# Order of guard tiles, turned maxima and rests in the first three heads, and of the bank copies in the second MLP

**Profile.** One profiled execution on the slowest core, in us unless ns is written; L12 is line 12 of the kernel. 1 busy time (PEld: TensorE's weight loads), 2 busy tenths in 40 slices (PEclk: granted clock), 3 DMA queues, 4 the chain that ended last, 5 costly groups with the idle time before them and its releaser, 6 DMA issues.

```text
span 792.8 us, 13200 instructions
## 1 busy us (share of the span) xinstructions
PE 783.7 (99%) x4363; PEld 738.5 (93%) x4364; DVE 558.0 (70%) x964; ACT 490.3 (62%) x854; POOL 295.2 (37%) x330
## 2 busy tenths in 40 slices
PE   8999999999999999999999999999999999999998
PEld 5888999999999999999999999998998998998896
DVE  6778878878875555543543454388888888898886
ACT  4766778778787111111211144489999999999996
POOL 7876888898883895000000046540000000000000
PEclk9999999999999999999999999999999999999999
DMA  8645474464422342000000034400001001001001
GB/s 220 179 119 142 108 196 125 126 179 124 122 62 74 101 120 68 1 0 0 0 0 0 0 94 145 133 28 1 1 1 40 0 0 40 0 0 40 1 1 40
DMA packets 30310, 52.15 MB, mean 66 GB/s; under 512 B 9181, under 2 KB 11322, under 8 KB 30266
## 3 DMA queue, kind: packets, MB, share of 16 engines
q1 hardware_dynamic: 30266, 51.59, 22.7%
HBM read 29.40 MB, written 3.19 MB: 41 GB/s over the span
## 4 chain that ended last, share of the span: by engine, by line
PE 85%; DVE 8%; ACT 5%; issue 1%; ACTq 0%; DVEq 0%
PE ps L213 29%; PE ps L1270 16%; PE ps L1284 13%; PE ps L772 4%; PE ps L805 4%; PE ps L818 4%; PE ps L857 4%; PE ps L849 4%; PE ps L850 4%; PE ps L735 2%; DVE g_f L1470 1%; ACT scratch L1353 1%; DVE corr L1454 1%; DVE scratch L1463 1%; ACT scratch L1351 1%
## 5 line engine op out<-in xcount | busy, mean ns | idle before, releaser
L219 ACT ACTIVATE g_hi<-g_f 128x384 fp32r<-128x384 f32 x127 | 66.8, 526 | 213.5 <-PE ps L1270 192.4
L223 DVE TENSOR_TENSOR g_lo<-g_f,g_hi 128x384 fp32r<-128x384 f32 x127 | 78.8, 620 | 79.8 <-ACT g_hi L219 79.8
L213 PE MATMUL ps<-x_hi,w_hi_b 128*128 (+1 forms) x352 | 118.8, 337 | 0.0
L213 PE MATMUL ps<-x_hi,w_lo_b 128*128 (+1 forms) x352 | 118.7, 337 | 0.0
L213 PE MATMUL ps<-x_lo,w_hi_b 128*128 (+1 forms) x352 | 118.7, 337 | 0.0
L989 ACT ACTIVATE probs_hi<-ps 128x768 fp32r<-128x768 f32 x96 | 78.1, 814 | 54.1 <-PE ps L818 53.4
L1121 DVE TENSOR_REDUCE row_max<-ps 128x1 fp32r<-128x768 f32 x96 | 90.8, 948 | 24.8 <-PE ps L772 24.2
L231 DVE TENSOR_SCALAR corr<-ps,alpha_c 128x384 f32<-128x384 f32 x64 | 39.5, 616 | 46.2 <-PE ps L213 45.8
L1519 POOL TENSOR_TENSOR w_lo_a<-stage,w_hi_a 128x512 fp32r<-128x512 f32 x10 | 13.3, 1351 | 157.2 <-ACT w_hi_a L1405 157.2
L407 DVE TENSOR_TENSOR probs_lo<-ps,probs_hi 128x768 fp32r<-128x768 f32 x64 | 60.6, 948 | 12.2 <-ACT ps L992 11.9
L213 PEld LDWEIGHTS ps<-x_hi,w_hi_b 128*128 128x128 f32 x352 | 66.1, 188 | 2.3 <-issue 0.2
(11 more groups left out here) (155 smaller groups left out, 2091.1 us busy)
## 6 DMA issues: line engine op xcount, KB each, us to landing
stage<-in_moe_w_in SPq DMA_DIRECT2D x27, 256.0 KB, 2.6
stage<-in_moe_w_out SPq DMA_DIRECT2D x27, 256.0 KB, 2.8
raw<-in_qk SPq DMA_DIRECT2D x16, 384.0 KB, 3.5
op_a<-head_hi SPq DMA_DIRECT2D x32, 192.0 KB, 3.1
v_raw<-in_v SPq DMA_DIRECT2D x16, 192.0 KB, 2.5
op_b<-head_hi SPq DMA_DIRECT2D x16, 192.0 KB, 2.9
op_b<-head_lo SPq DMA_DIRECT2D x16, 192.0 KB, 3.2
scratch<-spread SPq DMA_DIRECT2D x16, 192.0 KB, 3.8
```

The lines of the kernel that those rows point to most:

```text
L213: last = pe.matmul(h_ps[j % H_RING][:, 0:BLK], a[:, 0, w], x[:, kt, cols], start=(kt == 0 and i == 0), stop=(kt == KT - 1 and i == 2))
L219: act.activation(g_hi[:, j % 2], g_f[:, j % 2], ACT.Copy).then_inc(g_hi_made, 1)
L223: dve.tensor_tensor(g_lo[:, j % 2], g_f[:, j % 2], g_hi[:, j % 2].bitcast(F32), ALU.subtract)\
```

**Starting point.**

- median of three runs: 795.46 us (794.59 to 796.05)
- the profiled execution's time: 794.69 us
- its span: 792.8 us
- TensorE matmuls busy: 783.7 us (99%)
- VectorE busy: 558.0 us (70%)
- ScalarE busy: 490.3 us (62%)
- GpSimd busy: 295.2 us (37%)
- matmuls busy in 0 to 30, 30 to 50, 50 to 70, 70 to 90 us: 26.94, 19.65, 19.00, 19.20 us
- matmuls busy in 90 to 570 us: all the time
- matmuls busy in 594 to 598, 598 to 789 us: 3.37 us, all the time

**Task.**

```python
batch, n_heads, seq, head_dim = (2, 8, 768, 64)      # 16 centroids per head
q_assign = np.argmax(np.einsum('bhsd,hcd->bhsc', q_n, c_n), axis=-1)
k_assign = np.argmax(np.einsum('bhsd,hcd->bhsc', k_n, c_n), axis=-1)
mask = q_assign[:, :, :, None] == k_assign[:, :, None, :]
scores = scale * np.matmul(q, k.transpose(0, 1, 3, 2))
scores = np.where(mask, scores, -1000000000.0)
scores = scores - np.max(scores, axis=-1, keepdims=True)
attn = np.exp(scores)
attn = attn / (np.sum(attn, axis=-1, keepdims=True) + 1e-09)
x = np.matmul(attn, v)                               # then 1536 tokens x 512

h = x @ w_in                                         # first MLP, 512 -> 2048 -> 512
x = (np.maximum(h, 0.0) + alpha * np.minimum(h, 0.0)) @ w_out

h = x @ w_in                                         # second MLP, 512 -> 2048 -> 512
P = a[0] + a[1] * h + a[2] * h2 + a[3] * h3
Q = 1.0 + np.abs(b[0]) * np.abs(h) + np.abs(b[1]) * h2
out = (P / (Q + 1e-06)) @ w_out
```

**Change tried.** On TensorE in the first heads: the second turned maximum goes ahead of guard tile (0, 3) and one filler matmul (`keep_busy`) is left out; guard tile (0, 5) goes ahead of the second head's turned one-hots; `turn_max(0, 1)` goes ahead of `weigh_hi(1)`; `weigh_hi(2)` ahead of `score_b(3)`; `weigh_hi(7)` ahead of `sim(4)` and of guard tile (2, 1); `turn_onehot(3)` ahead of guard tile (2, 2). On VectorE the rest of score tile 11, the last of the second head, goes behind the row maximum of guard tile (2, 5). On ScalarE, in the second MLP, all three output banks of a block are copied between the absolute value and the first Horner step; before, one was copied there and two behind the slope.

```diff
--- before.py
+++ after.py
@@ -889,28 +889,27 @@
                 guard(0, 2)
                 keep_busy(1)
                 turn_first_max(0)
+                turn_first_max(1)
                 guard(0, 3)
-                keep_busy(1)
-                turn_first_max(1)
                 score_a(0)
                 turn_first_max(2)
                 score_b(0)
                 guard(0, 4)
                 score(1)
                 weigh_hi(0)
+                guard(0, 5)
                 turn_onehot(1)
                 score(2)
-                guard(0, 5)
+                turn_max(0, 1)
                 weigh_hi(1)
-                turn_max(0, 1)
                 weigh_lo(0)
                 guard(1, 0)
                 sim(2)
                 score_a(3)
                 weigh_lo(1)
                 guard(1, 1)
+                weigh_hi(2)
                 score_b(3)
-                weigh_hi(2)
                 sim(3)
                 score(4)
                 guard(1, 2)
@@ -933,13 +932,13 @@
                 guard(2, 0)
                 weigh_hi(6)
                 score(8)
+                weigh_hi(7)
                 sim(4)
                 guard(2, 1)
                 weigh_lo(6)
-                weigh_hi(7)
                 score(9)
+                turn_onehot(3)
                 guard(2, 2)
-                turn_onehot(3)
                 weigh_lo(7)
                 weigh_hi(8)
                 score(10)
@@ -1191,7 +1190,6 @@
                 take_guard(2, 3)
                 make_lo(dve, U + 4)
                 take_guard(2, 4)
-                make_lo(dve, U + 5)
                 for g in range(WRITTEN_OUT * U, UNITS):
                     n, s = g // U, g % U
                     if turned(n, s):
@@ -1199,6 +1197,7 @@
 
                     for m, t in guard_tiles(n, s, 1, 2, 3):
                         if (m, t) == (3, 0):
+                            make_lo(dve, 2 * U - 1)
                             take_max(2, 1)
                         take_guard(m, t)
                     if s == 1 and n + 3 < N:
@@ -1332,7 +1331,7 @@
                 at_least(act, den_made, n2)
                 act.activation(mag, h, ACT.Abs, bias=zero_c[:]).then_inc(abs_made, 1)
                 if j == 2 and ended is not None:
-                    end_ratio(ended, range(1))
+                    end_ratio(ended)
                 at_least(act, g_ready, n - 1)
                 if first_tile:
                     act.wait_ge(h_taken, n + H_RING)
@@ -1342,8 +1341,6 @@
                 at_least(act, newton1, n2 - 1)
                 act.activation(slope[:, j % 2], mag, ACT.Identity, scale=abs_b[:, 1:2],
                                bias=abs_b[:, 0:1]).then_inc(slope_made, 1)
-                if j == 2 and ended is not None:
-                    end_ratio(ended, range(1, TH))
                 if not first_tile:
                     act.wait_ge(ratio_made, n2)
                 hidden_hi(act, n - 1, j + 1)
@@ -1384,10 +1381,10 @@
                     act.wait_ge(ratio_made, n2 + 1 + i)
                     act.activation(g_hi[:, j % 2, c], g_f[:, j % 2, c], ACT.Copy).then_inc(g_hi_made, 1)
 
-            def end_ratio(b, tiles=range(TH)):
+            def end_ratio(b):
 
                 act.wait_ge(w_ready, 4 * J)
-                for t in tiles:
+                for t in range(TH):
                     if t < TH - 1:
                         act.wait_ge(out_acc_made, b * (TH - 1) + (t + 1))
                     else:
```

**After the run.** The edit hardly moved the run time (-0.13%).

| | before | after |
|---|---|---|
| median, 22 runs each | 795.16 us (794.47 to 796.05) | 794.12 us (793.34 to 795.25) |
| ratio, 95% interval | | 0.9987 (0.9982 to 0.9993) |
| span of the profiled execution | 792.8 us | 792.2 us |
| matmuls busy, 16 to 30 and 50 to 70 us | 13.59, 19.00 us | 14.00, 19.58 us |
| matmuls busy, 560 to 600 and 600 to 792 us | 39.37, 189.57 us | 40.00, 187.83 us |

The change makes the kernel faster by about 1.0 us, which is 0.13%. The forecast was 794.1 us. The profile says that the parts are not those that were forecast: the first heads gave about 1.5 us, and the second MLP gave nothing and took a little.

What follows compares the result with a forecast made beforehand. TensorE was taken to bound the kernel; 0.7 us from the first heads and 0.6 us from the second MLP sum to 1.3 us, 795.5 to about 794.1 us. Range: 792.5 to 795.7 us.

Steps and rivals of the forecast that it cites:

- Nearly all of the idle time lies in the first heads: Whole kernel: TensorE busy 783.7 of 792.8 us, with nearly all of its idle time in the first heads.
- The freed waits ahead of the turned maxima: First heads: two turned maxima come earlier, one giving 0.4 us, the other 0.5 us of TensorE waiting.
- The other swaps only fill gaps: First heads: swaps besides those for the two turned maxima and the removed filler matmul only fill gaps; no gain counted.
- VectorE turning the early gain into later waits: From 50 to 70 us VectorE, 84% busy, may cause later row-maximum waits; 0.7 us of early gain kept.
- The filler matmul and the first three maxima: First heads: removing the filler gives nothing, since TensorE and ScalarE form a chain; later guard tile (0, 3) may cost 0.1 us.
- The late slope: Second MLP, block's end: slope about 1.1 us later, hidden by TensorE's lead; 0.63 us bank wait goes, 0.6 us gained.
- its strongest way to a slower kernel: Second MLP: late slope pushes the ScalarE-VectorE chain, new waits in all blocks, early gain lost: 797.2 us; slower given 0.05.

Runs made afterwards that it cites:

- the fastest kernel tried: New first-heads order, old copies, second Horner step early, plus w_in tile 7 load issued about 5 us earlier, against the kernel before: 792.72 us, ratio 0.9969.

**Why the prediction was right in the sum and wrong in its parts.**

The forecast was 794.1 us and the kernel took 794.12 us, 1.04 us less than before. The main cause is the new order in the first heads, which makes the attention 1.46 us shorter, from the first score tile's second pass to the last turned maximum. The moved copies in the second MLP take 0.37 us back, which leaves 1.1 us. With the first part alone the ratio was 0.9987, the same as with the whole change. With the second MLP's part alone it was 1.0001 (0.9992 to 1.0010). The forecast said 0.7 us for the first and a gain of 0.6 us for the second. Two misses of 0.8 and 1.0 us cancelled, and that the sum came out is luck. The times do not separate the parts; this split is read from the profiles, one execution of each kernel.

**"Nearly all of the idle time lies in the first heads": misread.** Matmuls were idle for 9.1 us: 5.2 us in the first 90 us, 0.6 us for the bank, and 3.3 us behind the last matmul, which no part of the change touches.

**The freed waits ahead of the turned maxima: right, and sized well.** The forecast counted 0.4 and 0.5 us. Putting each order back alone cost 0.49 and 0.43 us of the attention. The first is more than the 0.35 us of the list, because the list counts from the end of the matmul before, while matmuls of 0.33 us otherwise start 0.17 us apart. So a short wait costs up to 0.16 us more than it shows: matmuls were idle in the attention for 2.56 us before and 1.51 us after, 1.05 us less, and it became 1.46 us shorter.

**"The other swaps only fill gaps": wrong for one of them.** Moving the first pass over probability tile 7 ahead of the fifth head's similarities covers the 0.32 us in which TensorE stood there. Put back alone, it cost 0.60 us; where 0.3 us of that comes from, behind the next turned maximum, was read from the timeline and not tested. The gap had a line in the list of waits of the kernel before, as 0.3 us with no releaser, and the forecast made nothing of it. The first pass over tile 2, moved ahead of a score tile, gave nothing, as forecast; the fourth head's turned one-hots were not tested alone.

**VectorE turning the early gain into later waits: it did not.** The forecast cut 0.9 us to 0.7 us for this. The waits for row maxima ahead of guard tiles are 1.8 us in the first 120 us before and after. One wait for VectorE is new, 0.28 us for `eq` at 41.4 us. The three parts put back one by one still sum to 1.52 us, against 1.46 us for the whole, so nearly all of the gain lasted.

**The filler matmul and the first three maxima: right.** The forecast said nothing gained and up to 0.1 us lost. It was 0.05 us lost.

**The late slope, "which TensorE's lead of a tile should hide": this step failed.** TensorE did stop waiting 0.63 us for its bank. But the slope comes 0.95 us later behind the absolute value at a block's end (the forecast said 1.1 us), the chain between ScalarE and VectorE steps across each boundary in 5.36 us instead of 4.84 to 5.12 us, and it had almost no room. It advances 4.07 us a tile, TensorE needs about 4.2 us, and in the kernel before it had caught up with TensorE for one step ahead of the third boundary (4.13 us) and for the last few tiles, where its step was 4.21 us. The step behind a boundary gives 0.2 us back, so the chain falls 0.34 and 0.32 us further behind at two boundaries and no further at the third. With TensorE itself ahead it never catches up, and TensorE stands 1.1 us for the last `g_lo` but one. The moved copies cost 0.37 us on the new order and 0.37 us on the old, each from two profiles without a wait for weights. The forecast had this mechanism as its strongest way to a slower kernel, at 797.2 us and without a sum for that figure. It gave the chain's length per tile as equal to TensorE's, and then did not ask how far behind the chain was.

The chain as the limit is shown, not only argued: with one VectorE instruction of 0.61 us taken out from between the two Newton steps and put where VectorE idled, the wait of 1.1 us went, and the kernel took 792.75 us (0.9975 of before) with the copies where the change has them, and 792.94 us with them where they were.

**0.36 us lost in the first MLP:** not foreseen. TensorE stood for a weight that GpSimd splits, in some executions and not in others; with that load issued about 5 us earlier, on the fastest kernel tried, it stood nowhere behind 200 us. That this is scatter of the load's landing rests on thirteen profiles, not on a test of the landing itself, and the one with the earlier load could have been without the wait by chance, as seven others were.

**What to carry to other kernels.**

When a wait of the busiest engine is removed, ask who is now next to last: here two engines at 62% and 70% busy set the end, and 1.1 us of a 1.8 us lead went back to them. Read such a chain by its step from tile to tile, at ordinary tiles and at block boundaries apart, and compare it with the busy engine's step; a chain that runs at its own pace to the last tile has no room, and what is put ahead of its links comes back at the end. Read a wait of pipelined matmuls by the distance of their starts, since the idle time shown is less than what is lost. An independent instruction between two links of the chain belongs where that engine idles: moving one such instruction gave 1.0 us, and the placing of the copies is worth 0.4 us.

**What the runs showed of the hardware that was not expected.**

The first 16 us scatter by 1.0 us between executions of nearly the same instructions (15.57 to 16.54 us to the first score tile's second pass), as much as the whole gain, while the 218 us of attention behind that matmul agree within 0.16 us. A load of 256 KB took 3.5 to 4.8 us from its issue to its reader at the same place of the kernel, in two groups (3.5 to 4.0 and 4.4 to 4.8 us), and only the slower group reached TensorE.

VectorE's multiply of two bf16 tiles in SBUF (`eq` by `rank`) takes 0.25 us in the median, and up to 1.8 us. The timelines of GpSimd and VectorE in the changed kernel, and under them those of the changed kernel with the first pass over tile 7 put back:

```profile
42.35 1.84 POOL L407 TENSOR_TENSOR probs_lo<-probs,probs_hi 128x768 fp32r<-128x768 f32 x1 [0.42 <-ACT probs L991]
...
42.95 1.35 DVE L1109 TENSOR_TENSOR eq<-eq,rank 128x192 bf16<-128x192 bf16 x1
```

```profile
42.50 1.85 POOL L407 TENSOR_TENSOR probs_lo<-probs,probs_hi 128x768 fp32r<-128x768 f32 x1 [0.96 <-ACT probs L991]
...
42.78 1.67 DVE L1109 TENSOR_TENSOR eq<-eq,rank 128x192 bf16<-128x192 bf16 x1
```

Both times the multiply began behind GpSimd's subtraction and ended 0.1 us behind its end (44.30 and 44.19, 44.45 and 44.35 us). In the kernel before it began at 43.14 us, 0.09 us ahead of GpSimd's, and took 0.25 us. The same holds in all thirteen profiles: the 49 multiplies that began behind such a GpSimd subtraction of 128x768 ended 0.11 to 0.12 us behind its end and took 0.97 to 1.79 us, and the three that began just ahead of one took 0.25 us. The Trainium skill, page "GPSIMD Engine Reference", section "1. Specifications", says that GpSimd shares its SBUF interfaces with VectorE and contends with VectorE instructions that have two SBUF inputs; these rows agree, and show the multiply held to the end of GpSimd's instruction. No run here was made to test it.
